# Own gate tiles for the second unit, and roots and reciprocals by logarithm and exponential on ScalarE

**Profiler page.** How to read it: one execution, slowest core, us unless ns; L and a number is a source line. 1 busy time by engine, 2 the same in 40 slices (tenths; PEclk the granted TensorE clock), 3 DMA queues, 4 the chain that set the end, 5 groups by cost and what they waited for, 6 DMA issues and landing times.

```text
span 978.6 us, 14428 instructions
## 1 busy us (share of the span) xinstructions
PE 858.2 (88%) x5692; PEld 742.6 (76%) x5692; DVE 567.6 (58%) x738; ACT 416.4 (43%) x589; POOL 372.6 (38%) x273
## 2 busy tenths in 40 slices
PE   0152688898999999989999989999999999999997
PEld 0152687887887788778877768887898989898987
DVE  5477998786979797979797852354312121212120
ACT  4446574636474746464656532443212121212121
POOL 3036364453545353545363522353613131313110
PEclk9966798988999999999999999999999999999999
DMA  8421525253424343444334243303010100000000
GB/s 340 120 75 49 164 66 164 83 151 111 136 85 130 117 131 94 122 132 115 100 115 137 77 136 116 140 1 113 1 44 23 39 27 34 32 33 0 31 3 33
DMA packets 70724, 88.46 MB, mean 90 GB/s; under 512 B 15360, under 2 KB 55296, under 8 KB 70144
## 3 DMA queue, kind: packets, MB, share of 16 engines
q1 hardware_dynamic: 70656, 87.53, 29.0%
HBM read 59.13 MB, written 28.39 MB: 89 GB/s over the span
## 4 chain that ended last, share of the span: by engine, by line
PE 43%; DVE 27%; issue 14%; ACT 7%; DMA 4%; POOL 3%; SPq 0%; DVEq 0%; POOLq 0%; ACTq 0%
PE bank L1061 43%; DVE t L807 3%; DVE t L826 3%; DVE ge L801 3%; DVE st L807 3%; DVE t L804 2%; DVE t L853 2%; DMA qt<-q_cols 2%; DVE kp L807 2%; DVE ge L804 2%; DVE qp L807 1%; DVE t L869 1%; DVE t L801 1%; DVE sc L807 1%; ACT t L594 1%
## 5 line engine op out<-in xcount | busy, mean ns | idle before, releaser
L482 POOL TENSOR_TENSOR gl<-ge,gh 128x512 fp32r<-128x512 f32 x96 | 133.3, 1388 | 228.2 <-ACT gh L594 227.3
L807 DVE TENSOR_TENSOR hm<-bank,hm 128x512 f32<-128x512 f32 x72 | 49.8, 692 | 226.5 <-PE bank L1061 224.7
L1061 PE MATMUL bank<-xh,wih 128*128 128x512 f32 (+1 forms) x336 | 127.8, 380 | 26.0 <-DVE xl L807 24.9
L1061 PE MATMUL bank<-gh,woh 128*128 128x512 f32 (+1 forms) x336 | 126.3, 376 | 5.9 <-ACT x2s L594 5.2
L1061 PE MATMUL bank<-xh,wal 128*128 128x512 f32 x324 | 126.1, 389 | 0.0
L1061 PE MATMUL bank<-xl,wah 128*128 128x512 f32 x324 | 126.1, 389 | 0.0
L1061 PE MATMUL bank<-xh,wah 128*128 128x512 f32 x324 | 126.0, 389 | 0.0
L482 POOL TENSOR_TENSOR hl<-hm,hh 128x512 fp32r<-128x512 f32 x36 | 46.5, 1293 | 205.8 <-ACT hh L594 205.8
L1061 PE MATMUL bank<-xl,wih 128*128 128x512 f32 (+1 forms) x336 | 123.5, 368 | 0.0
L1061 PE MATMUL bank<-xh,wil 128*128 128x512 f32 (+1 forms) x336 | 123.4, 367 | 0.0
L1061 PE MATMUL bank<-gl,woh 128*128 128x512 f32 (+1 forms) x336 | 121.9, 363 | 0.0
(11 more groups left out here) (89 smaller groups left out, 1744.4 us busy)
## 6 DMA issues: line engine op xcount, KB each, us to landing
q_cols<-qp SPq DMA_DIRECT2D x24, 384.0 KB, 2.8
qt<-q_cols SPq DMA_DIRECT2D x24, 384.0 KB, 4.1
k_cols<-kp SPq DMA_DIRECT2D x24, 384.0 KB, 3.0
kt<-k_cols SPq DMA_DIRECT2D x24, 384.0 KB, 4.3
vv<-in_v SPq DMA_DIRECT2D x12, 448.0 KB, 5.1
ar<-in_a_re SPq DMA_DIRECT2D x12, 384.0 KB, 3.2
ai<-in_a_im SPq DMA_DIRECT2D x12, 384.0 KB, 4.5
kd<-in_k SPq DMA_DIRECT2D x12, 384.0 KB, 6.6
```

What stands on the lines that cost most here:

```text
L482: return nc.gpsimd.tensor_tensor(dst, whole, high.bitcast(f32), ALU.subtract)
L807: return nc.vector.tensor_tensor(dst, a, b, op)
L1061: return nc.tensor.matmul(dst, lhsT, rhs, start=start, stop=stop)
```

**Starting point.**

| what | value |
|---|---|
| median of the timed runs | 973.26 us |
| profiled execution, its own time | 980.33 us |
| its span | 978.6 us |
| PE busy | 858.2 us (88%) |
| DVE busy | 567.6 us (58%) |
| ACT busy | 416.4 us (43%) |
| POOL busy | 372.6 us (38%) |
| mean granted TensorE clock | 0.958 of full speed |

**Computes.**

```python
# q, k, v, a_re, a_im: batch 4, heads 8, seq 768, head_dim 48, f32
mag = np.sqrt(a_re * a_re + a_im * a_im)
scale = np.minimum(mag, 0.999) / (mag + 1e-06)
a_re_n, a_im_n = (a_re * scale, a_im * scale)
for t in range(S):                                  # complex decay, state 48 x 48 per head
    ar, ai = (a_re_n[:, :, t, :, None], a_im_n[:, :, t, :, None])
    new_re = ar * S_re - ai * S_im
    new_im = ar * S_im + ai * S_re
    kv = np.einsum('bhd,bhe->bhde', k[:, :, t], v[:, :, t])
    S_re, S_im = (new_re + kv, new_im)
    y[:, :, t] = np.einsum('bhd,bhde->bhe', q[:, :, t], S_re)
# then on 3072 tokens of 384 channels
h = x @ w_in                                        # 384 -> 2048
g = np.where(h > 0.0, h, np.exp(np.minimum(h, 0.0)) - 1.0)
x = g @ w_out                                       # 2048 -> 384
h = np.maximum(np.maximum(x @ w1, x @ w2), x @ w3)  # 384 -> 768
out = h @ w_out2                                    # 768 -> 384
```

**Patch.** Unit 1 gets gate tiles of its own, laid over parts of the weight tiles that are filled later; the copies into those parts wait for unit 1. The square root becomes a logarithm and an exponential of half of it; the reciprocal becomes a logarithm and an exponential with scale -1; the sign of the real part is applied after the arctangent instead of before. The table of the logarithm and exponential set is asked for before the first instruction and after each arctangent, that of the sine before each arctangent and sine. Weight loads are spread over the positions, and all three lists of positions are new. Angles are kept in quarter turns with the sign changed.

```diff
+        ar2 = sb("ar2", [P, PAIR, W], f32, tmp)
...
+        t12 = sb("t12", [P, PAIR, W], f32, tmp)
...
+        def gates(u):
+            return second if u == 1 else usual
+        def users(u):
+            return 0 if u < 2 else 1 if u == 2 else u
...
             def load_a(u):
-                if u >= 1:
-                    sp.wait_ge(phi0, u)
+                if users(u):
+                    sp.wait_ge(phi0, users(u))
...
             def root(u):
-                nc.scalar.preload_act_table(ACT.Sqrt)
                 act.wait_ge(m2, u + 1)
-                func(t1[:, :, :], t2[:, :, :], ACT.Sqrt).then_inc(mag, 1)
-                back()
+                func(g.t3, g.t2, ACT.Ln).then_inc(ln1, 1)
+                act.wait_ge(ln1, u + 1)
+                func(g.t2, g.ar, ACT.Abs)
+                func(g.t1, g.t3, ACT.Exp, scale=0.5).then_inc(mag, 1)
-            def ln_first(u):
-                func(t3[:, :, :], t1[:, :, :], ACT.Ln).then_inc(ln1, 1)
-            def ln_second(u):
-                func(t1[:, :, :], t1[:, :, :], ACT.Ln, bias=epsc[:, 0:1]).then_inc(ln2, 1)
+            def small(u):
+                act.wait_ge(den, u + 1)
+                func(g.t1, g.t3, ACT.Exp, scale=-0.5).then_inc(rmag, 1)
+                act.wait_ge(rmag, u + 1)
+                func(g.t1, g.t1, ACT.Ln, scale=EPS, bias=1.0).then_inc(ln2, 1)
+            def inverse(u):
+                act.wait_ge(den, u + 1)
+                func(g.t2, g.t2, ACT.Ln).then_inc(lnd, 1)
+                act.wait_ge(lnd, u + 1)
+                func(g.t2, g.t2, ACT.Exp, scale=-1.0).then_inc(inv, 1)
...
             def w_in_high(z):
                 act.wait_ge(l_wi[z], 16)
+                if z == 2:
+                    act.wait_ge(tan, UPC)
+                    act.wait_ge(phi0, UPC)
+                if z == 3:
+                    act.wait_ge(qpd, UPC * PAIR)
+                    act.wait_ge(kpd, UPC * PAIR)
...
             def squared(u):
-                stt(t2[:, :, :], t3[:, :, :], M2_LEAST, t2[:, :, :], ALU.max, ALU.add).then_inc(m2, 1)
-                dve.wait_ge(m2, u + 1)
-                ts(t3[:, :, :], ar[:, :, :], 0.0, ALU.is_lt, -2.0, ALU.mult).then_inc(neg, 1)
+                stt(g.t2, g.t3, M2_LEAST, g.t2, ALU.max, ALU.add).then_inc(m2, 1)
             def denominator(u):
-                stt(t2[:, :, :], t3[:, :, :], 1.0, t1[:, :, :], ALU.add, ALU.mult).then_inc(sgn, 1)
-                dve.wait_ge(sgn, u + 1)
-                tt(t2[:, :, :], ar[:, :, :], t2[:, :, :], ALU.add).then_inc(den, 1)
+                tt(g.t2, g.t2, g.t1, ALU.add).then_inc(den, 1)
-            def reciprocal(u, e):
-                dve.wait_ge(den, u + 1)
-                nc.vector.reciprocal(t2[:, e, :], t2[:, e, :]).then_inc(rec, 1)
             def clamp(u):
-                stt(t3[:, :, :], t3[:, :, :], LN_CLAMP, t3[:, :, :], ALU.min, ALU.add).then_inc(clp, 1)
+                dve.wait_ge(rmag, u + 1)
+                ts(g.t3, g.t3, 2.0 * LN_CLAMP, ALU.min, 0.5, ALU.mult).then_inc(clp, 1)
             def negative(u):
-                ts(ar[:, :, :], ar[:, :, :], 0.0, ALU.is_lt, 0.5, ALU.mult).then_inc(neg2, 1)
+                ts(g.ar, g.ar, 0.0, ALU.is_lt, -2.0, ALU.mult).then_inc(neg, 1)
+            def signed(u):
+                dve.wait_ge(atn, u + 1)
+                stt(g.t2, g.ar, 1.0, g.t2, ALU.add, ALU.mult).then_inc(sgn, 1)
...
-                if x == FIRST_POS:
-                    load_weights((0, 1))
-                if x == -16:
-                    load_weights((2, 3))
+                if x in SPLIT["w_load"]:
+                    load_weights(SPLIT["w_load"].index(x))
...
     AT_SECOND = {
-        "square": -13, "square_im": -13, "squared": -16, "root": -12, "denominator": -13, "ln_first": -12, "ln_second": -12,
+        "square": -39, "square_im": -37, "squared": -38, "root": -34, "denominator": -34, "inverse": -34, "clamp": -31,
...
             def second(g):
                 if g == begins(t) and t >= 1:
-                    pe.wait_ge(x2a, 2 * t)
-                    pe.wait_ge(x2v, t)
+                    pe.wait_ge(x2a, 2 * t - 1)
```

More of the change, by code:

```diff
@@ L1 @@
 import math
+from collections import namedtuple
 from contextlib import ExitStack
@@ L54, in build @@
     AT = {
[L55 to L63, removed]
+        "square": -21, "square_im": -21, "squared": -20, "root": -17, "denominator": -17, "inverse": -13, "clamp": -15,
@@ new lines, in build @@
+        "log_decay": -15, "signed": -8, "tangent": -11, "arctan": -9, "angle": -8, "scan_lam": -10, "center": -10, "exps": -7,
+        "ends": -5, "scan_phi": -7, "reduced": -6, "decayed_a": -10, "decayed_b": -8, "sines": -4, "rotate_q_a": -4,
+        "rotate_k_a": -2, "rotate_q_b": 2, "rotate_k_b": 6, "state_decay": 3, "s_a": 6, "s_b": 10, "kr_a": 7, "kr_b": 11,
+        "masked_a": 6, "masked_b": 10, "kr_evac_a": 6, "kr_evac_b": 11, "state_decayed_a": 6, "state_decayed_b": 8, "y_a": 8,
+        "y_b": 11, "inc_a": 10, "inc_b": 14, "state_add_a": 10, "state_add_b": 14, "x_high_a": 9, "x_low_a": 9, "x_high_b": 12,
@@ L64, in build @@
+        "x_low_b": 12, "load_a": -22, "load_q": -7, "load_k": -7, "load_v": 7, "store_q_a": -3, "load_qt_a": -1,
+        "store_k_a": -2, "load_kt_a": 6, "store_q_b": 8, "load_qt_b": 8, "store_k_b": 8, "load_kt_b": 8, "store_ends": -6,
+        "load_ends": -4, "tile": 13, "negative": -13, "small": -15,
     }
     AT_FIRST = {
-        "square": -17, "square_im": -20, "squared": -17, "root": -17, "denominator": -14, "ln_first": -16, "ln_second": -13,
-        "reciprocal_a": -10, "clamp": -14, "log_decay": -18, "reciprocal_b": -11, "negative": -11, "tangent": -10, "arctan": -9,
@@ L69, in build @@
[L69 to L73, removed]
@@ L74, in build @@
-        "load_q": -17, "load_k": -22, "load_v": -11, "store_q_a": -8, "load_qt_a": -7, "store_k_a": -7, "load_kt_a": -3,
-        "store_q_b": -4, "load_qt_b": -1, "store_k_b": -3, "load_kt_b": -3, "store_ends": -1, "load_ends": 2, "tile": 11,
+        "square": -26, "square_im": -25, "squared": -36, "root": -24, "denominator": -29, "inverse": -21, "clamp": -23,
+        "log_decay": -20, "signed": -20, "tangent": -21, "arctan": -20, "angle": -17, "scan_lam": -20, "center": -18,
+        "exps": -16, "ends": -15, "scan_phi": -16, "reduced": -16, "decayed_a": -17, "decayed_b": -15, "sines": -15,
@@ new lines, in build @@
+        "rotate_q_a": -13, "rotate_k_a": -12, "rotate_q_b": -10, "rotate_k_b": -10, "state_decay": -8, "s_a": 0, "s_b": 9,
+        "kr_a": 3, "kr_b": 12, "masked_a": 5, "masked_b": 8, "kr_evac_a": 6, "kr_evac_b": 10, "state_decayed_a": -15,
+        "state_decayed_b": -6, "y_a": 5, "y_b": 12, "inc_a": 7, "inc_b": 12, "state_add_a": 5, "state_add_b": 13, "x_high_a": 6,
+        "x_low_a": 5, "x_high_b": 11, "x_low_b": 13, "load_a": -32, "load_q": -28, "load_k": -28, "load_v": -26,
+        "store_q_a": -15, "load_qt_a": -14, "store_k_a": -15, "load_kt_a": -10, "store_q_b": -11, "load_qt_b": -7,
@@ L76, in build @@
+        "store_k_b": -12, "load_kt_b": -4, "store_ends": -16, "load_ends": -12, "tile": 5, "negative": -20, "small": -21,
     }
     AT_SECOND = {
-        "square": -13, "square_im": -13, "squared": -16, "root": -12, "denominator": -13, "ln_first": -12, "ln_second": -12,
-        "reciprocal_a": -9, "clamp": -11, "log_decay": -13, "reciprocal_b": -6, "negative": -11, "tangent": -8, "arctan": -6,
-        "angle": -6, "scan_lam": -9, "center": -8, "exps": -8, "ends": -6, "scan_phi": -6, "reduced": -6, "decayed_a": -7,
@@ L87, in build @@
-        "load_qt_b": 7, "store_k_b": 7, "load_kt_b": 8, "store_ends": -10, "load_ends": -6, "tile": 15,
+        "square": -39, "square_im": -37, "squared": -38, "root": -34, "denominator": -34, "inverse": -34, "clamp": -31,
+        "log_decay": -29, "signed": -27, "tangent": -34, "arctan": -30, "angle": -22, "scan_lam": -28, "center": -25,
+        "exps": -27, "ends": -26, "scan_phi": -22, "reduced": -22, "decayed_a": -28, "decayed_b": -14, "sines": -16,
+        "rotate_q_a": -13, "rotate_k_a": -10, "rotate_q_b": -5, "rotate_k_b": -7, "state_decay": 8, "s_a": 1, "s_b": 6,
@@ new lines, in build @@
+        "kr_a": 3, "kr_b": 8, "masked_a": 0, "masked_b": 7, "kr_evac_a": 3, "kr_evac_b": 8, "state_decayed_a": 4,
+        "state_decayed_b": 5, "y_a": 3, "y_b": 10, "inc_a": 3, "inc_b": 12, "state_add_a": 3, "state_add_b": 12, "x_high_a": 3,
+        "x_low_a": 3, "x_high_b": 11, "x_low_b": 11, "load_a": -45, "load_q": -41, "load_k": -43, "load_v": -4,
+        "store_q_a": -12, "load_qt_a": -3, "store_k_a": -9, "load_kt_a": -3, "store_q_b": -2, "load_qt_b": 5, "store_k_b": 0,
+        "load_kt_b": 5, "store_ends": -23, "load_ends": -19, "tile": 17, "negative": -33, "small": -32,
@@ L117, in build @@
         halfpi = sb("halfpi", [P, 1])
-        epsc = sb("epsc", [P, 1])
+        tmp = ExitStack()
+        sb("first_chunk", [P, KC, T], f32, tmp)
+        t32 = sb("t32", [P, PAIR, W], f32, tmp)
+        tmp.close()
```

(174 more changed lines are left out.)

70 lines of the change are left out of this document (29 added, 41 removed).

**After the run.** New time over old: 0.9567, so faster.

The changed kernel takes 931.8 us (median of 4 runs, 930.67 to 932.65) against 973.93 us for the kernel before (4 runs). The ratio is 0.9567, 95% interval 0.9546 to 0.9587. The profiled span went from 978.6 to 930.9 us, 47.7 us less. The timed gain is 42.1 us: the traced execution of the kernel before (980.33 us) was 4.7 us longer than the longest of its four timed ones, and where in it these microseconds lie isn't known.

The account below looks back on a forecast made before the run. The prediction took PE as close to its limit but still held by VectorE's chain in the steady stretch. Its terms, 15 + 20 + 22 = 57 us, gave about 917 us; it predicted 918, 8 times in 10 within 897 to 942.

Parts of the forecast that it names:

- VectorE gives up 40 us and PE can absorb about half: 22 us: Steady part, 200 to 590 us: VectorE gives up some 40 us, PE absorbs about half before binding itself; 22 us gained.
- ScalarE stays off the limit, under 1 us per unit net: Steady part: ScalarE gains four activations, loses two table loads, under 1 us per unit net; at 59% busy not the limit.
- Of the 21.0 us wait for the first x tile 15 come back, and 20 more as the thin stretch fills up: Start: 15 us of TensorE's x-tile wait return; earlier unit 1 scores fill 75 to 125 us, another 20 us.
- The clock rises sooner: From 75 to 125 us, granted clock 0.64 and 0.75: fuller PE work raises it sooner, within the 20 us term.
- The slower side: Start 15 us later from ScalarE's longer chain and waiting weight copies, in-order waits cancel steady gain: about 985 us; slower 0.04.

**Why the sum was right in its size and wrong in its causes.**

The forecast was 918 us in a range of 897 to 942; measured were 931.8, a gain of 42 us where 57 were added up. The marks below are the starts of VectorE's copies of finished tiles of the first MLP: two half tiles, then one tile for each chunk of two units. A chunk's length is the time from one such mark to the next (from the first full tile's to the second's, where nothing else is said). Point by point:

**The main cause of the gain.** The traced gain of 47.7 us (about 5 us more than the timed gain) has two halves, and each needed more than one part of the change. (1) The start, 26 us: unit 1's own gate tiles and the early positions that they allow. With unit 1 back on shared tiles, and unit 1 and the weight copies at their old positions, the end of the second half tile went from 213.29 back to 240.05 us (239.51 before the change), and the steady chunk stayed at 90.8 us. The relieved VectorE has a share in the start too: with the reciprocals put back that mark was at 229.84 us, 16.6 us later. So has the list of units 2 to 11, put back alone: 220.52 us, 7.2 us later. Own tiles with unit 1 at its late positions were not tried, so the tiles, the early positions and the weight copies' positions are not told apart. (2) The steady part, 21 us: the new position list together with the relieved VectorE. The table has the length of one chunk:

| steady chunk, us | reciprocals on VectorE | logarithm and exponential on ScalarE |
|---|---|---|
| old list | 95.4 (kernel before) | 94.1 (new arithmetic alone), 94.2 (with own tiles) |
| new list | 96.7 and 98.6 (reciprocals put back) | 90.8 (changed kernel) |

The kernel with the reciprocals put back keeps a list that was made without them. Whether another list would have shortened the chunk with the reciprocals still on VectorE was not tried, so "together" is shown for these two lists only.

**"VectorE gives up 40 us and PE can absorb about half: 22 us."** The size came out right (21.2 us from the second half tile to the last, and per chunk 9.3 us of VectorE's work for 4.6 us of time), but by luck, for the cause was not. Nor was "half" a bound: the row that the forecast cites leaves TensorE idle for 3.5 of 100 us, so 14 in 390. What the stretch really had to give, in the kernel before and in the changed one:

```profile
200.00:590.00 390.00, 371.03 (x2903) 313.18 (x2902) 322.15 (x432) 218.98 (x310) 180.73 (x134) 0.97 0.41 118
...
200.00:590.00 390.00, 386.54 (x2899) 324.84 (x2900) 285.63 (x412) 226.62 (x334) 182.77 (x138) 1.00 0.40 125
```

TensorE's idle time went from 19.0 to 3.5 us (per chunk from 4.5 to 0.7). The steady gain fits what TensorE had idle; half of VectorE's relief is not what set it. The new arithmetic in the old positions took 8.4 us per chunk off VectorE and gave 1.3 us, and in timed runs nothing (ratio 1.0005, 0.9985 to 1.0026). The step that failed is to take an engine at 87% busy for the bound and price its relief by busy time. Each engine works through its own part of the list in order: with the reciprocals gone, the chain went on through the same queues, where the MLP group's exponential stood behind sines and two table loads of 1.28 us on ScalarE (in the kernel with the new arithmetic alone one started at 420.34 us, right behind a load that ran from 419.05). VectorE's wait for it grew from 8.1 to 15.3 us per chunk. Only when the list was laid anew did the chain become 92% matmuls, from 66% with the new arithmetic in the old positions. With the old list in the changed kernel the time was 954.4 us. With only the steps behind the sines (rotations, scores, outputs, x tiles) at their old positions it was 943.1 us, so no single group of positions carries it.

**"ScalarE stays off the limit, under 1 us per unit net."** Right for its busy time: 56.78 us per chunk before, 57.46 after, for two units. It says nothing of the order in its queue, which is where VectorE waited with the new arithmetic alone. The forecast's rows had the prices: four activations of 0.85 us more, two table loads of 1.28 us less.

**"Of the 21.0 us wait for the first x tile 15 come back, and 20 more as the thin stretch fills up."** Right in kind, too high in size, and this is nearly the whole miss against the traced gain of 47.7 us: 35 us were counted, 20.5 came by the end of the first half tile and 26.2 by the end of the second. The wait itself did fall by 15 us, from 21.0 to 6.1, but the first MLP matmul starts only 8.8 us earlier (78.31 against 87.15 us). Two terms were missing. First, unit 1's gates don't only fill idle time in the first 45 us, they take turns with unit 0's on three engines: the first scores come 3.5 us later (48.4 against 44.9 us), and with unit 1 back on shared tiles at its late positions they came at 44.4. Secondly, the first x tile still comes last in line. Its last low half, in the changed kernel:

```profile
70.85 0.48 ACT L633 ACTIVATE xh<-bank 128x384 fp32r<-128x384 f32 x1
...
72.96 1.75 DVE L868 TENSOR_TENSOR wil<-wir,wih 128x1536 fp32r<-128x1536 f32 x1
74.63 1.82 DVE L868 TENSOR_TENSOR qp<-qd,cs 128x384 f32<-128x384 f32 x1
...
76.84 0.95 DVE L865 SCALAR_TENSOR_TENSOR t<-t 128x768 f32<-128x768 f32 x1
77.71 0.55 DVE L868 TENSOR_TENSOR xl<-bank,xh 128x384 fp32r<-128x384 f32 x1
78.31 0.58 PE L1123 MATMUL bank<-xh,wih 128*128 128x256 f32 x1 [6.12 <-DVE xl L868]
```

The high half is there at 71.3 us; the low half starts at 77.71, behind unit 1's rotations, a weight's low half and the first step of unit 2's gates. Another guess was that unit 1's rotation of q ahead of unit 0's masks held the first matmul by some 5 us. With that rotation moved back the mask ran 5.7 us earlier and the first MLP matmul only 0.35 us, since ScalarE's queue held the next step just as long. What the best order would give was not tried.

**"The clock rises sooner."** It does: the granted clock from 75 to 125 us is 0.82 and 0.86 where it was 0.64 and 0.75. From 100 to 200 us it is still below 1.00 (0.86, 0.86, 0.93), and from 125 to 150 us it is even lower than before (1.00), so the thin stretch is fuller but not full. What the clock alone gave back is not separated from the fuller stretch.

**The slower side** was put at 985 us, with the start 15 us later and no steady gain. The in-order waits behind it are real: the chain of the kernel with the arithmetic alone goes through them for a third of its chunk. With the new list they are off PE's path.

**What to carry to other kernels.**

Where all engines walk one hand-laid order, the busy share of the fullest engine doesn't price a relief: look in the chain for what stands behind the removed work in the same queues, and don't count on the gain before the order is laid anew. Test such a change both ways, each part alone and each part taken away; here the new arithmetic was worth 0 us alone, and putting back only its reciprocals cost 35 to 42 us. Look also at how long the engine that should profit is idle: here the steady gain came out near that, and not near the relief. Tiles of its own for the second unit pay at the start of a pipeline, but the first consumer still waits as long as its producers' queues have other units' steps in front.

**What the runs showed of the hardware that I had not expected.**

VectorE's same instruction took up to four times as long beside a GpSimd instruction. In the changed kernel, VectorE and then GpSimd:

```profile
307.02 2.21 DVE L868 TENSOR_TENSOR qp<-qd,sn 128x384 f32<-128x384 f32 x1
309.16 1.51 DVE L862 TENSOR_SCALAR ge<-ge 128x512 f32<-128x512 f32 x1
...
306.74 2.07 POOL L514 TENSOR_TENSOR t<-t 128x768 f32<-128x768 f32 x1 [1.59 <-DVE t L862]
308.77 1.61 POOL L517 TENSOR_TENSOR gl<-ge,gh 128x512 fp32r<-128x512 f32 x1
```

The product, whose mean in the kernel before is 0.55 us, took 2.21 us and ended 0.4 us behind GpSimd's; the 128x512 `ge<-ge` step behind it, 0.41 to 0.47 us in twelve of this chunk's sixteen, took 1.51 us. The Trainium skill says in "SBUF — State Buffer", section "Who interferes with whom", that VectorE shares a port pair with GpSimd: an instruction with two inputs in SBUF contends with a GpSimd instruction that reads SBUF, and in a two-port mode the one that issues first holds the pair for its whole instruction. This trace agrees for the product: GpSimd's began at 306.74 us, the product at 307.02, and it ended behind GpSimd's. Such delays eat part of the relief, though not all of the rise that follows is shown to come from GpSimd: the mean of that `ge<-ge` step rose from 540 to 738 ns over the execution (96 of them, 51.9 to 70.9 us), a third of what the reciprocals gave (24 of 2.54 us, 61 us).

The Trainium skill says in "ScalarE: Activation LUTs", section "Table sets: the hidden batching unit", that logarithm and exponential have a set in common and the square root another. The trace agrees: 34 table loads from 150 to 590 us, where there were 52, at 1.28 us each.
